# Moving W and the hrow-to-yrow tiles to multiples of 256 bytes in their partition

**Profiler page.** One profiled execution on the slowest core, in us unless ns is written; L12 is line 12 of the kernel. 1 busy time (PEld: TensorE's weight loads), 2 busy tenths in 40 slices (PEclk: granted clock), 3 DMA queues, 4 the chain that ended last, 5 costly groups with the idle time before them and its releaser, 6 DMA issues.

```text
span 728.7 us, 13666 instructions
## 1 busy us (share of the span) xinstructions
PE 661.3 (91%) x3733; PEld 533.3 (73%) x3734; DVE 351.1 (48%) x623; ACT 295.7 (41%) x443; POOL 195.6 (27%) x291
## 2 busy tenths in 40 slices
PE   2999379999999999872899999999999999999994
PEld 1888258888888888551588888888888888888883
DVE  3887674564556556117632626235244444522211
ACT  2444634464556446062522626235234444422220
POOL 2000021222122222100322434444343534433332
PEclk9999689999999999985999999999999999999998
DMA  6976777755575561452541545516336372212110
GB/s 203 373 277 222 249 258 297 244 171 205 199 240 179 195 218 44 151 183 82 173 162 58 183 148 172 185 58 227 106 90 233 95 247 68 69 58 58 44 58 19
DMA packets 40003, 118.44 MB, mean 163 GB/s; under 512 B 9533, under 2 KB 10557, under 8 KB 38413
## 3 DMA queue, kind: packets, MB, share of 16 engines
q1 hardware_dynamic: 27222, 89.51, 36.1%
q0 software_dynamic: 10608, 28.08, 11.8%
q10 hardware_dynamic: 2154, 0.60, 0.4%
HBM read 103.40 MB, written 18.43 MB: 167 GB/s over the span
## 4 chain that ended last, share of the span: by engine, by line
PE 85%; DMA 5%; DVE 4%; issue 3%; ACT 2%; POOL 0%; SPq 0%; POOLq 0%; DVEq 0%; ACTq 0%
PE bank L750 11%; PE bank L771 11%; PE bank L752 11%; PE bank L770 11%; PE bank L751 11%; PE bank L772 11%; PE bank L759 5%; PE bank L741 3%; PE bank L644 2%; PE bank L637 2%; PE bank L624 1%; DMA xrow<-x_d,picked_ids 1%; PE bank L670 1%; DVE at_row L1017 1%; DMA x_all<-x_d 1%
## 5 line engine op out<-in xcount | busy, mean ns | idle before, releaser
L750 PE MATMUL bank<-W,xTh 128*128 (+1 forms) x360 | 150.9, 419 | 5.2 <-DVE xTl L1063 2.8
L770 PE MATMUL bank<-W,hTh 128*128 x360 | 142.8, 397 | 1.4 <-DVE yrow L1079 0.8
L771 PE MATMUL bank<-W,hTh 128*128 x360 | 143.5, 399 | 0.0
L752 PE MATMUL bank<-W,xTl 128*128 (+1 forms) x360 | 143.1, 398 | 0.0
L751 PE MATMUL bank<-W,xTh 128*128 (+1 forms) x360 | 142.4, 396 | 0.0
L772 PE MATMUL bank<-W,hTl 128*128 x360 | 142.3, 395 | 0.0
L520 ACT ACTIVATE hrow<-bank 128x512 f32<-128x512 f32 x90 | 53.6, 596 | 156.9 <-PE bank L752 156.9
L524 ACT CAST hTh<-bank 128x512 fp32r<-128x512 f32 x90 | 52.8, 587 | 152.4 <-PE bank L759 152.4
L1069 DVE TENSOR_TENSOR hTl<-bank,hTh 128x512 fp32r<-128x512 f32 x90 | 62.1, 689 | 96.8 <-ACT hTh L524 96.7
L1063 DVE TENSOR_TENSOR xTl<-bank,xTh 128x512 fp32r<-128x512 f32 x47 | 32.5, 692 | 128.0 <-ACT xTh L516 128.0
L770 PEld LDWEIGHTS bank<-W,hTh 128*128 128x128 f32 x360 | 67.9, 189 | 19.0 <-issue 2.4
(11 more groups left out here) (162 smaller groups left out, 638.8 us busy)
## 6 DMA issues: line engine op xcount, KB each, us to landing
raw<-moe_w_dram SPq DMA_DIRECT2D x64, 512.0 KB, 6.1
x_all<-moe_w_dram SPq DMA_DIRECT2D x64, 512.0 KB, 6.1
qkv<-att_in_dram SPq DMA_DIRECT2D x12, 1024.0 KB, 6.8
x_d<-x_all SPq DMA_DIRECT2D x12, 256.0 KB, 7.5
out_dram<-zeros SPq DMA_DIRECT2D x1, 3072.0 KB, 13.4
x_all<-x_d SPq DMA_DIRECT2D x12, 256.0 KB, 5.9
xrow<-x_d,picked_ids POOLq DMA_INDIRECT x45, 4.1
gate_row<-gates_d,picked_gate POOLq DMA_INDIRECT x29
```

What stands on the lines that cost most here:

```text
L750: pe.matmul(h_ps[half][:, :], xTh[:, k, :], hi, start=(k == 0), stop=False)
L752: last = pe.matmul(h_ps[half][:, :], xTl[:, k, :], hi, start=False, stop=(k == KD - 1))
L770: pe.matmul(y_ps[:, :], hTh[:, k, :], hi, start=(k == 0), stop=False)
L771: pe.matmul(y_ps[:, :], hTh[:, k, :], lo, start=False, stop=False)
```

**Old kernel.**

- median of 3 runs: 727.5 us (727.25 to 727.71)
- profiled execution, its own time: 730.47 us
- its span, first to last instruction: 728.7 us
- mean granted TensorE clock: 0.967
- busy: PE / DVE / ACT / POOL: 661.3 / 351.1 / 295.7 / 195.6 us
- instructions: 13666
- DMA: 118.44 MB, mean 163 GB/s

**Computes.**

```python
out[:, :, sl] = intra + inter            # attention, block by block
kv_state = lam_block * kv_state + einsum('bhsd,bhse->bhde', kb_dec, vb)
...
for e in range(E):                       # first mixture; the second loops over k = 0, 1 too
    mask = expert_idx == e
    h = np.maximum(x[mask] @ w1[e], 0.0)
    out[mask] = gate_w[mask, None] * (h @ w2[e])
```

**Modification.**

`to_line` takes an unused tile that fills the partition up to the next multiple of 256 bytes. It is called before W, and again before hrow, after the groups that are laid over each other are given back. W_at, where the tiles over W begin, follows W. No instruction, wait, DMA or order is edited.

```diff
         zeros = sb("zeros", [P, D])
 
+        def to_line(name):
+
+            rest = -nc.sbuf_base % 256 // 4
+            if rest:
+                sb(name, [P, rest])
+
+        to_line("rest_w")
         W_at = nc.sbuf_base + 4 * WN * 4
         W = sb("W", [P, 2, 4, WN], F32R)
...
         mid.close()
+        to_line("rest_h")
         hrow = sb("hrow", [P, 2, HF])
```

**After the run.** Faster: a run takes 1.2% less time than it did.

The change makes the kernel faster by 1.2%: 719.33 us median (714.84 to 720.82) against 727.46, ratio 0.9878 with a 95% interval of 0.9834 to 0.9921. The forecast was 727.3 with a range of 712.0 to 729.3: the range holds the time, and the case that was called the likeliest, no change, did not come. The range reached so low only to take in rival A, a chance of 0.24 whose mechanism the experiments refute, so that it held the time was luck. The prediction's own sign of being wrong, a spacing moved by more than 0.7 ns, did appear.

What follows compares the result with a forecast made beforehand. TensorE's matmuls were taken to bound the kernel. The terms, 0 + 0 + 0 - 0.2 us (VectorE and ScalarE, transposes and weight loads, W products, DMAs), took the 727.5 us median to 727.3, range 712.0 to 729.3.

Steps and rivals of the forecast that it cites:

- the case that was called the likeliest: Whole kernel: time stays within 0.2% of before, 725.6 to 728.1 us; chance 0.59.
- rival A: Products with W: W's start costs extra operand blocks; aligned, 64-byte blocks give 715.2 or 712.2 us; chance 0.24.
- The prediction's own sign of being wrong: Spacing of the 2160 products with W moves by more than 0.7 ns, worth 1.5 us.
- What bounds the kernel: TensorE, busy 661.3 of 728.7 us; a stage lasts as long as its matmuls follow each other.
- Parts 1 and 2: VectorE and ScalarE instructions, then transposes and weight loads: both 0, with 0.4 and 0.2 us either way.
- Part 3: The 2160 products with W: 0 taken, from 0 to 20.8 ns each, at most 44.9 us, gained or lost.
- The rule set beside this part: Products with W: the same number of 16-byte lines is read before and after, so 0 gain.
- Part 4: DMAs on the chain: rows touch fewer 256-byte blocks; 0.2 us gained, between 0 and 1.3 us.
- Rival B: Weights and W are read side by side; like starts collide, +12.3 to +15.3 us, 739.8 to 742.8; chance 0.10.
- Rival C: Stage 0's half-clock part doubles or falls away: 1.7 us, 729.0 or 725.6; chance 0.05 slower, 0.02 faster.
- Nothing would take up the gain: Expert stages: a gain in the products with W would show in full, as VectorE has 39% of the stage.

**Why the prediction was right or wrong.**

**What bounds the kernel**: right. The gain is TensorE's, in the stretches where it was busy all the time, apart from the 1.5 us that stage 0 gained by the clock.

**Parts 1 and 2**: right. ScalarE's copies to xT and x_all, VectorE's product to kdec and the one to hTl, groups by shape in the changed kernel:

```profile
L1077 DVE TENSOR_TENSOR hTl<-bank,hTh 128x512 fp32r<-128x512 f32 x90 | 62.0, 689 | 91.7 <-ACT hTh L532 86.4 <-issue 5.2
...
L901 DVE TENSOR_TENSOR kdec<-qkv,mask 128x512 f32<-128x512 f32 x12 | 8.2, 685 | 0.0
...
L493 ACT COPY xT<-bank 128x512 f32<-128x512 f32 x12 | 7.0, 586 | 28.6 <-PE bank L652 28.6
L498 ACT COPY x_all<-bank 128x512 f32<-128x512 f32 x12 | 7.0, 586 | 3.9 <-PE bank L678 3.8
```

They are the numbers of the earlier trace rows, though xT went from 192 to 96 and x_all from 96 to 0. The weight loads of xrow's transposes have a median of 140 ns, 141 in the earlier trace rows. The unused matmuls after stage 0 take 5.32 us where the earlier trace rows has 5.31, but that says nothing of placement: zeros and ident lie before the first filler, and no run moves them.

**Part 3**: the step that failed. The bounds were right: 0 to 20.8 ns a product, of which 7.7 and 3.8 came. The value taken in between, 0, rested on L838 as the nearest row. That row was not near: it streams zeros at half the pace, 429 ns a pass, and it has zeros and ident at one distance only. The transposes, too, run at half pace (108 to 109 ns for 128 columns), and keep it in every run, wherever xrow lies. The working said that such a stream could hide the cost and that the trace never shows W at another start, and then weighed these rows as evidence all the same. With no row that bears on a term of 44.9 us, the chance of a gain should have been nearer to even. The reading of the clock at the start of this part was off as well: stage 0 begins at the full level (granted clock 1.00 from 94 to 106 us), and the half level of the earlier trace rows is a spell in it from 106 to 110 us; the 426.7 ns taken from it stand.

The rule set beside this part, 16-byte cachelines of the Trainium skill (SBUF — State Buffer, Specifications), gave no gain. All starts here are multiples of 32, so the number of such lines never changed, and the spacing did: the runs neither show nor refute that line size, but counting lines does not say what this stream costs. The same page (Who interferes with whom) says of TensorE's two read ports, one for the moving operand and one for the weights, that they are independent, and that TensorE never waits on anyone. The measurement does not agree, as far as the time goes: where the weights lie changes the pace of the stream of W, by up to 7.7 ns in 234.5.

**Part 4**: 0.2 us was forecast and can't be told. On the chain the reload of x_all took 4.35 us instead of 5.59, a gather of xrow 3.76 instead of 3.69, the store from yrow 2.55 as before, acc at the end 2.65 instead of 2.70; these are single transfers. In the median weights landed in 6.7 us instead of 6.1, and gathers of xrow in 3.6 instead of 4.1. There is no common sign.

**Rival A** had the size of the outcome (712.2 and 715.2 us, 227 to 228 ns) by a wrong mechanism: blocks that W touches. The sign that was to show it, a spacing of 227 or 228 ns, came and would have misled. W at 128 with the weights at 0 touches as many blocks of 64 as the changed kernel and gains nothing; both at 96 touch two more and gain all. **Rival B** had the mechanism nearly: the price depends on the places of both reads that run side by side, and on their distance alone as far as the second product shows. But it assumed that like starts collide, and so forecast a loss; like starts are the best of the eight distances tried. **Rival C** happened in part: the spell at the half level moved out of stage 0 into the unused matmuls ahead of it. Stage 0 gained 1.5 us by it in the profiled execution, and its price is a part of the 1.05 us lost before it.

"Nothing would take up the gain" was said of VectorE's busy share and was wrong in small: the chain over yrow and acc held TensorE back in stage 1, by the starts, for 2.3 us in one execution and 0.8 in another (14.99 and 13.48 us against 12.69 with the wait taken away). A share of busy time does not show how much slack a chain of waits has left.

What stays open: whether the two reads slow each other and by what, why 192 is not like 64, why the first product's best is 229.4 and the second's 226.8 (with ScalarE and VectorE both at rest they are alike, 226.8 and 226.9; while ScalarE works the first has 231.4 and the second 226.7), and what the remaining 13.5 ns over 213.3 are. No run took the weights' loads or the DMAs away or tried distances finer than 32 bytes.

**What to carry to other kernels.**

Where matmuls stream four-byte operands at full pace, place the moving tile and the weights' tile at the same offset modulo 256 bytes and look at the spacing of the starts; here it was worth 1.2 to 1.8% for 320 unused bytes of a partition, and moving either tile alone was worth nothing that could be told. Judge a placement by rows of the same pace, and of tiles that stand at more than one distance: here the products at the half clock and the transposes at half the pace did not show what the full stream pays. When the bounding engine gets faster by 2% of a tile, look for the chain that was hidden with less slack than that.

**What the runs showed of the hardware.**

The spacing of float32r matmuls of 512 columns at the full granted clock depends on the distance between moving operand and weights modulo 256 bytes: 226.8 ns at 0, 229.0 at 64, 233.2 to 234.5 at 32, 96, 128, 160 and 192. A shift of 256 bytes changed nothing (226.9). At the half clock level the spacing was 426.7 or 426.8 ns in the first product at distances 160, 96 and 64, where the full level has 233.2, 233.9 and 229.7; for distance 0 no run shows it.
